# Attention with a feed-forward network: q doubled by a transfer, and the splits of q and k half a head earlier

## The edit

`q_his` and `q_los` become the two halves of one tile `q_pair`. From head 13 on ScalarE writes q's high part into partitions 0 to 63 alone, VectorE its low part into partitions 0 to 63 alone, and one transfer on ScalarE's queue (64 partitions, 3,584 bytes each) copies both into partitions 64 to 127. ScalarE issues it after the first exponential of the head before; TensorE waits for it ahead of the head's scores. The splits of head n + 2 now stand in the second half of head n (before: of head n + 1 at the start of head n), TensorE's transposes and VectorE's `turn_qk` move by the same step.

```diff
--- before.py
+++ after.py
@@ -123,8 +123,7 @@
         x_hi = sb("x_hi", [P, PAIRS, S], F32R)
         x_lo = sb("x_lo", [P, PAIRS, S], F32R)
         k_stack = [sb(f"k_stack{i}", [P, S], F32R) for i in range(2)]
-        q_his = [sb(f"q_his{i}", [P, S], F32R) for i in range(2)]
-        q_los = [sb(f"q_los{i}", [P, S], F32R) for i in range(2)]
+        q_pair = [sb(f"q_pair{i}", [P, 2, S], F32R) for i in range(2)]
         prob_hi = [sb(f"prob_hi{u}", [T, 2, S], F32R) for u in range(2)]
         prob_lo = [sb(f"prob_lo{u}", [T, 2, S], F32R) for u in range(2)]
         v_pair = [sb(f"v_pair{i}", [T, NT, 2, D], F32R) for i in range(2)]
@@ -149,6 +148,9 @@
         cap_sb = sb("cap_sb", [P, 1])
         tanh_scale = sb("tanh_scale", [P, 1])
 
+        q_his = [q_pair[i][:, 0, :] for i in range(2)]
+        q_los = [q_pair[i][:, 1, :] for i in range(2)]
+
         t_ps = pb("t_ps", [P, 512])
         s_ps = pb("s_ps", [P, 2, 512])
         o_ps = [pb(f"o_ps{i}", [P, 512]) for i in range(2)]
@@ -172,6 +174,7 @@
         k_lo_ready = sem("k_lo_ready")
         q_lo_ready = sem("q_lo_ready")
         q_doubled = sem("q_doubled")
+        q_copied = [sem(f"q_copied{i}") for i in range(2)]
         scores_ready = sem("scores_ready")
         tanh_ready = sem("tanh_ready")
         prob_ready = sem("prob_ready")
@@ -423,8 +426,10 @@
                     pe.wait_ge(k_lo_ready, n + 1)
                     if n < H:
                         pe.wait_ge(q_doubled, n + 1)
+                    elif n == H:
+                        pe.wait_ge(q_hi_ready, n + 1)
                     else:
-                        pe.wait_ge(q_hi_ready, n + 1)
+                        pe.wait_ge(q_copied[i], 16 * ((n - H + 1) // 2))
                 wait(pe, tanh_ready, m - 1 if m <= FIRST else m)
                 for j in range(2):
                     c = 2 * u + j
@@ -621,8 +626,6 @@
                         for items in plan[s]:
                             gap(b, items)
                         continue
-                    if H < n < TURNED - 1:
-                        transpose_qk(n + 1)
                     if n > H:
                         scores(2 * n)
                     gap(b, plan[s][0])
@@ -632,6 +635,8 @@
                     scores(2 * n + 1)
                     if s:
                         prob_v(2 * (n - 1) + 1)
+                    if n + 2 < TURNED:
+                        transpose_qk(n + 2)
                     gap(b, plan[s][2])
                     if s and s % 2 == 0:
                         denominators(n // 2 - 1)
@@ -645,9 +650,15 @@
                 wait(act, scores_ready, 2 * (n - 1))
                 nc.scalar.copy(keys_in_order(n, k_stack[i][D:P, :]), keys_of(n, turned[D:P, 0:S])).then_inc(k_hi_ready, 1)
                 last = nc.scalar.copy(q_his[i][0:D, :], turned[0:D, 0:S])
-                if n >= H:
+                if n == H:
                     last = nc.scalar.copy(q_his[i][D:P, :], turned[0:D, 0:S])
                 last.then_inc(q_hi_ready, 1)
+
+            def copy_q(n):
+
+                act.wait_ge(q_lo_ready, n + 1)
+                act.dma_start(q_pair[n % 2][D:P, :, :].bitcast(F32),
+                               q_pair[n % 2][0:D, :, :].bitcast(F32)).then_inc(q_copied[n % 2], 16)
 
             def soft_exp(m):
 
@@ -751,11 +762,11 @@
                         for items in plan[s]:
                             gap(b, items)
                         continue
-                    if H < n < TOTAL - 1:
-                        split_qk(n + 1)
                     if s:
                         move_half(n - 1)
                     soft_exp(2 * n)
+                    if n + 1 < TOTAL:
+                        copy_q(n + 1)
                     gap(b, plan[s][0])
                     round_prob(2 * n)
                     if s and s % 2 == 0:
@@ -763,6 +774,8 @@
                     gap(b, plan[s][1])
                     soft_exp(2 * n + 1)
                     round_prob(2 * n + 1)
+                    if n + 2 < TOTAL:
+                        split_qk(n + 2)
                     if s:
                         copy_low(n - 1)
                     gap(b, plan[s][2])
@@ -783,7 +796,7 @@
                 nc.vector.tensor_sub(keys_in_order(n, k_stack[i][0:D, :]), keys_of(n, turned[D:P, 0:S]),
                                      keys_in_order(n, k_stack[i][D:P, :]).bitcast(F32)).then_inc(k_lo_ready, 1)
                 dve.wait_ge(q_hi_ready, n + 1)
-                for rows in (slice(0, D), slice(D, P)):
+                for rows in (slice(0, D), slice(D, P)) if n <= H else (slice(0, D),):
                     last = nc.vector.tensor_sub(q_los[i][rows, :], turned[0:D, 0:S],
                                                 q_his[i][0:D, :].bitcast(F32))
                 last.then_inc(q_lo_ready, 1)
@@ -997,10 +1010,6 @@
                         continue
                     if s == 0 and b > 1:
                         turn_rows(b - 2, CO - 1)
-                    if H < n < TOTAL - 1:
-                        split_qk(n + 1)
-                    if TURNED <= n + 2 < TOTAL:
-                        turn_qk(n + 2)
                     split_v(n)
                     if s:
                         add_half(n - 1)
@@ -1016,6 +1025,10 @@
                         low_sum(n // 2 - 1)
                     sum_chunks(2 * n + 1)
                     low_prob(2 * n + 1)
+                    if n + 2 < TOTAL:
+                        split_qk(n + 2)
+                    if TURNED <= n + 3 < TOTAL:
+                        turn_qk(n + 3)
                     if s:
                         add_parts(n - 1)
                     if 0 <= j < COMPACT and s % 2 == 1:
```

## What the kernel has to compute

```python
# q, k, v: (4, 12, 448, 64); w_in: (768, 2048); w_out: (2048, 768); all float32
scores = (1 / sqrt(64)) * (q @ k^T)
scores = cap * tanh(scores / cap)                 # cap = 30
attn = exp(scores - max(scores)); attn /= sum(attn) + 1e-9
x = (attn @ v), heads side by side                # (1792, 768)
h = x @ w_in
g = h where h > 0, else exp(min(h, 0)) - 1
out = g @ w_out                                   # (1792, 768)
```

## The kernel as it stood

| | |
|---|---|
| median of 3 runs | 687.47 us (687.01 to 689.13) |
| profiled execution, its own time | 688.34 us |
| its span in the profile | 686.5 us |
| TensorE (PE) busy | 667.3 us, 97% |
| VectorE (DVE) busy | 545.6 us, 79% |
| ScalarE (ACT) busy | 473.7 us, 69% |
| GpSimd (POOL) busy | 65.5 us, 10% |
| DMA queue q1 | 140.45 MB, 68.2% of the time of 16 engines |
| granted TensorE clock | full, 1.00 in all stretches |

### One profiled run, no edit

How to read it: one execution, slowest core, us unless ns; L and a number is a source line. 1 busy time by engine, 2 the same in 40 slices (tenths; PEclk the granted TensorE clock), 3 DMA queues, 4 the chain that set the end, 5 groups by cost and what they waited for, 6 DMA issues and landing times.

```text
span 686.5 us, 9367 instructions
## 1 busy us (share of the span) xinstructions
PE 667.3 (97%) x3223; PEld 588.6 (86%) x3223; DVE 545.6 (79%) x876; ACT 473.7 (69%) x653; POOL 65.5 (10%) x99
## 2 busy tenths in 40 slices
PE   7999899999899999999999999999999999999997
PEld 5665798977889899999889999999999999999996
DVE  4898999999999999989899899999999885443000
ACT  6999699998988558888878657888888532331000
POOL 4423100011011000010111000001111100000000
PEclk9999999999999999999999999999999999999999
DMA  6355377787797759889766558889774527887663
GB/s 152 78 153 156 96 260 260 231 278 251 243 290 252 249 188 246 222 218 298 197 201 220 158 168 228 241 230 264 226 217 166 182 93 234 237 268 249 236 209 61
DMA packets 144575, 144.28 MB, mean 210 GB/s; under 512 B 93560, under 2 KB 118544, under 8 KB 138384
## 3 DMA queue, kind: packets, MB, share of 16 engines
q1 hardware_dynamic: 140368, 140.45, 68.2%
q0 software_dynamic: 2304, 2.89, 1.7%
q10 hardware_dynamic: 1856, 0.34, 0.3%
HBM read 112.90 MB, written 30.76 MB: 209 GB/s over the span
## 4 chain that ended last, share of the span: by engine, by line
PE 59%; issue 23%; DMA 9%; DVE 6%; ACT 2%; POOL 1%; SPq 0%; POOLq 0%; DVEq 0%; ACTq 0%
PE acc_ps L498 14%; PE acc_ps L499 14%; PE acc_ps L500 14%; PE o_ps L452 4%; DMA den_rows<-den_sb 4%; DMA recip_rows<-recip_compact 4%; PE s_ps L437 2%; PE s_ps L431 2%; PE o_ps L473 2%; PE o_ps L477 2%; DMA denom<-recip_rows 1%; POOL denom L1082 1%; DVE prob_lo L814 1%; DVE q_los L787 1%; DMA qk_nat<-in_k 1%
## 5 line engine op out<-in xcount | busy, mean ns | idle before, releaser
L498 PE MATMUL acc_ps<-x_hi,w_pair 128*128 128x448 f32 x379 | 139.4, 368 | 1.8 <-DVE e_sb L919 1.8
L498 PE MATMUL acc_ps<-g_hi,w_pair 128*128 128x448 f32 x384 | 140.7, 366 | 0.0
L499 PE MATMUL acc_ps<-g_lo,w_pair 128*128 128x448 f32 x384 | 140.5, 366 | 0.0
L500 PE MATMUL acc_ps<-g_hi,w_pair 128*128 128x448 f32 x384 | 140.2, 365 | 0.0
L499 PE MATMUL acc_ps<-x_lo,w_pair 128*128 128x448 f32 x379 | 138.7, 366 | 0.0
L500 PE MATMUL acc_ps<-x_hi,w_pair 128*128 128x448 f32 x379 | 138.5, 365 | 0.0
L661 ACT ACTIVATE prob<-s_ps,tanh_scale 112x896 f32<-112x896 f32 x78 | 78.3, 1004 | 22.8 <-PE s_ps L437 22.1
L664 ACT ACTIVATE prob<-prob,cap_sb 112x896 f32<-112x896 f32 x84 | 87.8, 1046 | 2.7
L717 ACT ACTIVATE e_sb<-acc_ps 128x448 f32<-128x448 f32 x64 | 34.6, 540 | 76.1 <-PE acc_ps L500 59.0
L814 DVE TENSOR_TENSOR prob_lo<-prob,prob_hi 112x896 fp32r<-112x896 f32 x72 | 78.0, 1084 | 1.6 <-ACT prob_hi L672 1.6
L498 PEld LDWEIGHTS acc_ps<-x_hi,w_pair 128*128 128x128 f32 x379 | 71.2, 188 | 9.3 <-DVE w_pair L939 2.9
(11 more groups left out here) (90 smaller groups left out, 1001.4 us busy)
## 6 DMA issues: line engine op xcount, KB each, us to landing
w_pair<-w_split SPq DMA_DIRECT2D x48, 768.0 KB, 5.5
w_pair<-w_split SPq DMA_DIRECT2D x36, 1024.0 KB, 5.3
w_split<-w_pair SPq DMA_DIRECT2D x16, 768.0 KB, 5.3
w_split<-w_pair SPq DMA_DIRECT2D x12, 1024.0 KB, 7.4
qk_nat<-in_q SPq DMA_DIRECT2D x72, 112.0 KB, 4.7
qk_nat<-in_k SPq DMA_DIRECT2D x70, 112.0 KB, 4.9
w_raw<-in_moe_w_in SPq DMA_DIRECT2D x16, 384.0 KB, 4.0
w_raw<-in_moe_w_out SPq DMA_DIRECT2D x12, 512.0 KB, 4.8
```

Source lines behind the costliest of these rows:

```text
L498: nc.tensor.matmul(acc[:, 0:S], wh, rows_hi(a), start=first and a == 0, stop=False)
L499: nc.tensor.matmul(acc[:, 0:S], wh, rows_lo(a), start=False, stop=False)
L500: last = nc.tensor.matmul(acc[:, 0:S], wl, rows_hi(a), start=False, stop=final and a == blocks[-1])
```

## Timing with the edit

About level: a run takes 0.49% more time than it did.

| | before | changed |
|---|---|---|
| median of 20 runs each, in turn | 689.44 us (687.01 to 692.15) | 693.26 us (688.18 to 698.96) |
| ratio, 95% interval | | 1.0049 (1.0027 to 1.0070) |
| profiled execution, its own time | 688.34 us | 689.99 us |
| span in the profile | 686.5 us | 687.8 us |
| VectorE busy | 545.6 us | 521.1 us |

The changed kernel is 0.5% slower, and its runs spread over 11 us where those of the kernel before spread over 5. The profiled execution is one of its shortest, so its trace shows only part of the loss: 1.3 us of span.

What follows compares the result with a forecast made beforehand. TensorE sets the end, with batch 1's laced heads bound by VectorE and later batches by TensorE. Gains of 4.5 to 5.5 us and about 1 us, capped by TensorE's deficit, were taken as -5 of 687.5: 682.5 us, range 678.5 to 687.0.

Steps and rivals of the forecast that it cites:

- VectorE binds batch 1, and its spared 0.62 us per head is worth 4.5 to 5.5 us there.: Batch 1's laced heads: VectorE loses 22 us of work, but only the 7 to 9 heads where it is late count.
- ScalarE's issue costs about what the spared copy did.: ScalarE, per head: a 0.53 us copy goes, an issue comes, about as costly if like SyncE's of 0.52 us.
- The transfer has about 10 us, and loads land after 4.7 us.: Copy of q, 0.23 MB per head: most of a head before TensorE asks for it; loads of q land after 4.7 us.
- About 1 us more comes from batches 2 and 3.: Batches 2 and 3, bound by TensorE with small losses: about 1 us expected of the other losses.
- Moving the split brings the sums forward and shrinks the waits.: Split behind the head's last probabilities fills VectorE's wait for TensorE's third gap; waits for low sums (6.1 us), activation (1.8) shrink.
- The sum is -5 us.: Whole kernel: TensorE can't win more than its deficit, so -5 us of 687.5, giving 682.5 us.
- the cap of 5.8 us: TensorE between 100 and 200 us: its deficit of 29 missing instructions at 0.2 us each, the most it can win.
- The strongest way to a slower end: late copies at the scores, 692 us.: Many heads' scores: DMA engines, 0.80 busy, deliver copies late, TensorE waits half a microsecond, VectorE's gain lost; slower: chance 0.10.

## Afterwards

### Why the prediction was wrong

It forecast 682.5 us, 5 us faster, with 10% for a slower kernel. The kernel is 0.5% slower (693.26 against 689.44 us, ratio 1.0049, interval 1.0027 to 1.0070). The forecast was a ratio of 0.993, so some 8 us are to be explained. Heads are numbered through, 12 to a batch.

**The main cause: at a few heads the copy of q lands after TensorE asks for it.** With the second halves of q written by ScalarE and VectorE again at only the two heads of each batch where copies came last (6 of 35), the kernel took 688.56 us where the changed one took 691.08 beside it, the ratio to the kernel before went from 1.0032 to 0.9994, and the slowest of 12 runs from 697.7 to 692.1 us. In four kernels with and without a second edit this one was worth 3.2 us (1.7 to 4.8), or 2.8 us (1.4 to 4.3) without the longest run. It undoes the wait and the load of these six transfers at once, so no run has the price of the late landing by itself; the trace shows the wait: at heads 30 and 42 the scores started 0.09 us after the landing, with TensorE idle for 1.2 and 1.4 us ahead. This makes up for the loss, not for the whole miss: the kernel so mended is level with the kernel before and 4 to 5 us above the forecast.

Point by point:

- *VectorE binds batch 1, and its spared 0.62 us per head is worth 4.5 to 5.5 us there.* Right, and a little too small. The changed trace is 6.4 us ahead at the last head of batch 1, a second one 5.4 us. With the new order but the double writes it was 1.1 us ahead: the relief made the gain, not the order.
- *ScalarE's issue costs about what the spared copy did.* Right: 0.47 us against 0.53 us.
- *The transfer has about 10 us, and loads land after 4.7 us.* This step failed: the sum had no term for a wait at the scores. Both numbers are typical ones (the room was 10.5 us in the median), and the wait is decided by the worst head. In the sixth head of a batch, the shortest one, the copy for the next head went out at 479.39 us and TensorE was ready for it at 486.81 - 1.43 = 485.38, so it had 6.0 us. It took 7.3, while its packets shared full DMA engines (share 0.95 to 1.08) with weight transfers that took 9 to 10 us there; the median over all copies was 4.1 us, the least 2.6. The Trainium skill, "DMA: Bandwidth & Descriptors", section "Issuing engines are not separate DMA queues", says that transfers from ScalarE's and SyncE's queues run on the same 16 engines and interleave. This trace agrees: a queue of its own did not keep the copy from landing 7.3 us after its issue.
- *About 1 us more comes from batches 2 and 3.* Wrong in sign: from there to the last head the trace lost 7.7 us (from 6.4 us ahead to 1.3 behind), 2.9 of it at the late copies of heads 30 and 42, 3.8 where batches end, 1.0 before head 46, where VectorE had waited for a reciprocal.
- *Moving the split brings the sums forward and shrinks the waits.* Half right. The wait for the low sums went from 6.1 to 2.2 us, but in the last head of a batch the split, the subtraction and the turn now stand between the last probabilities and the last pair's sums, and TensorE stands idle for the denominators (1.34 and 1.36 us at 237 and 402 us). With the order alone changed the kernel took 696.90 us, ratio 1.0114. Yet with these splits put behind the last pair, and all else as changed, the median stayed (691.09 against 691.08 us), so this part of the loss is shown in the traces and not in the times.
- *The sum is -5 us.* Its terms, 4.5 to 5.5 us in batch 1 and 1 us later, add up to 5.5 to 6.5 us; no reason was given for taking 5 but the cap of 5.8 us, and batch 1 alone won 5.4 and 6.4 us.
- *The strongest way to a slower end: late copies at the scores, 692 us.* The mechanism happened, at a few heads and not at many. That its number lies 1.3 us from the measured time is luck: it counted VectorE's gain as lost, and the gain was there. The trace of before held what should have raised the chance: a share of 0.80 as a mean, with 0.97 from 300 to 325 us, and around the sixth head of batch 3, the shortest, weight fetches that took 9.5 and 8.6 us where their medians were 5.5 (768 KB) and 5.3 us (1,024 KB).

Two more things were looked at as causes.

The load on the DMA engines: weights of 768 KB landed after 5.5 us in the median in the kernel before and 5.4 with the new order alone, and after 5.9 to 6.7 us in the four traces with 35 transfers (the changed kernel twice, the transfer with the old order, and the transfer that nobody waits for). That last one, beside the new order and the double writes, took 699.40 us against 696.90 without it, a difference that is likely but not secured. The reciprocals landed after 4.8 us before and 6.1 in the changed kernel, but 5.8 with the new order alone, so most of that is not the load. VectorE waited 12.8 us for them instead of 2.9; of this 0.80 us reached TensorE in the traced run. With the six late heads written twice and the batch ends mended, such a wait cost 4.4 us in one head of the traced run, and that kernel's ratio was 0.9969. What these waits cost over many runs stays open.

The clock: it made the kernel with the transfer alone slower, but not the changed one. With the transfer alone and the old order, TensorE waited up to 4.2 us for the copy, the granted clock then was 0.50 for 3.41 us, and each such stretch cost about 1.8 us more; that kernel took 696.38 us, and the mean clock of its runs was 0.990 in the median. The mean clock of the changed kernel was 0.998 and 0.999 (20 and 12 runs), that of the kernel before 0.995 and 0.996 (13 and 35 runs): by an estimate from these, the changed kernel lost about 2 us less by the clock than the kernel before, and is slower all the same. Within the changed kernel the clock is part of the spread: its longest runs, 698.2 and 699.0 us, had 0.995 and 0.993. What else they look like was not traced; that their copies come later is likely and not shown.

### What to carry to other kernels

A transfer that replaces work of an engine has to land in time in the shortest stage with the fullest DMA engines, so compare the longest landing in that stage with the room there, not the median with a typical stage. Before an issue is moved forward, look at what it waits for: put at the end of ScalarE's head, it held ScalarE idle for 38.2 us, and the kernel stayed at 693.64 us. Where only a few stages are too short, keep the engines' work in those: here six of 35 made the difference. And a reordering that is good in the steady state should be read once more at the end of a batch, where work that was harmless comes to stand in front of the chain that the next stage waits for.

### What the runs showed of the hardware that was not expected

- TensorE's granted clock fell to 0.50, its 1.2 GHz level, for 3.41 us after single waits, in an engine that is busy 97% of the time. It fell after 4.15, 3.75 and 3.42 us of idle time, after 2.87, 2.68 and 2.49 us, and also after 1.77, 1.78, 1.79 and 1.83 us (the last with a second wait of 2.13 us behind it), but not after 2.27 us in the kernel before nor after 2.28 us with the new order alone. So a wait of 2 us can cost 2 us or nearly 4. The Trainium skill, "TensorE: Matmul & The Clock Gate", section "What's actually happening", names 1.2 GHz as the level of an idle array; the 0.50 agrees.
- A trace at clock 1.00 throughout need not be the typical run: the kernel before was traced at 1.000, and the median of its later runs was 0.995 and 0.996.
- A transfer that is issued earlier doesn't have to land earlier. The copy for head 42 went out 3.6 us after the start of head 41 and landed 10.9 us after it; with the issue moved to the end of ScalarE's head it went out at 1.5 us and landed at 12.0 us.
- Two changes that cost 1.1% each when made alone cost 0.5% together (1.0114 and 1.0112, against 1.0049).
- The spread changed with the late heads: the longest of 12 runs was 697.7 and 700.2 us in the two kernels that copied all 35 heads, and 692.1 and 692.4 us in the two that wrote the six late ones twice.
